# The two heads of a pair put out together, their probability-value matmuls alternating between the two halves of the output partitions

**Profiler page.** The page is one execution under the profiler, slowest core; times in us unless marked ns, Lnnn a source line. Parts: engine busy times, 40 slices in busy tenths (PEclk is TensorE's granted clock), DMA queues, the critical chain, the costliest instruction groups (busy, mean ns, idle before and its releaser), DMA issues.

```text
span 847.5 us, 16157 instructions
## 1 busy us (share of the span) xinstructions
PE 822.3 (97%) x6061; PEld 779.3 (92%) x6061; DVE 376.1 (44%) x731; ACT 291.0 (34%) x911; POOL 157.0 (19%) x178
## 2 busy tenths in 40 slices
PE   8799999999999999999999999999999999999998
PEld 5687777868899999999999999999999999999998
DVE  4478988968641222212222121221215719266380
ACT  3456664746511111111111111111114627265360
POOL 3443452624474000000000000002650000000000
PEclk9589999979999999999999999999999999999999
DMA  6444342420232000000000000000310010100001
GB/s 172 137 142 141 96 140 72 145 87 14 63 99 76 1 1 3 2 1 1 2 2 2 1 1 2 1 1 26 86 40 2 2 56 0 42 14 28 28 0 56
DMA packets 15356, 37.76 MB, mean 45 GB/s; under 512 B 1716, under 2 KB 1832, under 8 KB 15304
## 3 DMA queue, kind: packets, MB, share of 16 engines
q1 hardware_dynamic: 15304, 37.01, 14.2%
HBM read 32.28 MB, written 4.72 MB: 44 GB/s over the span
## 4 chain that ended last, share of the span: by engine, by line
PE 90%; DMA 4%; issue 2%; DVE 1%; POOL 1%; ACT 0%; SPq 0%; DVEq 0%; POOLq 0%
PE ps L407 24%; PE ps L409 24%; PE ps L408 24%; PE ps L425 4%; PE ps L463 4%; DMA vg<-v_grp 3%; PE ps L445 2%; PE ps L466 2%; PE ps L422 2%; DMA stage<-w_slots 2%; PE ps L434 2%; POOL vd L335 1%; PE ps L448 1%; PE ps L552 1%; DVE xq_lo L947 1%
## 5 line engine op out<-in xcount | busy, mean ns | idle before, releaser
L408 PE MATMUL ps<-x_lo,wa_hi 128*128 128x288 f32 x768 | 226.6, 295 | 0.0
L409 PE MATMUL ps<-x_hi,wa_hi 128*128 128x288 f32 x768 | 226.6, 295 | 0.0
L407 PE MATMUL ps<-x_hi,wa_lo 128*128 128x288 f32 x768 | 226.2, 294 | 0.0
L909 DVE SCALAR_TENSOR_TENSOR h_lo<-ps,h_hi 128x288 fp32r<-128x288 f32 x128 | 58.5, 457 | 313.4 <-ACT h_hi L702 313.4
L702 ACT ACTIVATE h_hi<-ps 128x288 fp32r<-128x288 f32 x128 | 52.8, 412 | 341.9 <-PE ps L409 341.9
L407 PE MATMUL ps<-h_hi,wb_lo 128*128 128x288 f32 x512 | 151.1, 295 | 3.7 <-issue 3.7
L408 PE MATMUL ps<-h_lo,wb_hi 128*128 128x288 f32 x512 | 150.6, 294 | 0.0
L409 PE MATMUL ps<-h_hi,wb_hi 128*128 128x288 f32 x512 | 150.5, 294 | 0.0
L407 PEld LDWEIGHTS ps<-x_hi,wa_lo 128*128 128x128 f32 x768 | 144.2, 188 | 0.7 <-issue 0.6
L409 PEld LDWEIGHTS ps<-x_hi,wa_hi 128*128 128x128 f32 x768 | 144.4, 188 | 0.0
L408 PEld LDWEIGHTS ps<-x_lo,wa_hi 128*128 128x128 f32 x768 | 144.1, 188 | 0.0
(11 more groups left out here) (100 smaller groups left out, 1179.2 us busy)
## 6 DMA issues: line engine op xcount, KB each, us to landing
stage<-w_slots SPq DMA_DIRECT2D x48, 256.0 KB, 2.7
qk<-qk_t SPq DMA_DIRECT2D x16, 586.0 KB, 8.8
vw<-v_win SPq DMA_DIRECT2D x16, 305.0 KB
vg<-v_grp SPq DMA_DIRECT2D x16, 288.0 KB
out_t<-ostage SPq DMA_DIRECT2D x16, 288.0 KB, 2.1
hh<-v_mix SPq DMA_DIRECT2D x4, 72.0 KB
um<-u_mix SPq DMA_DIRECT2D x1, 72.5 KB
taps<-conv_w SPq DMA_DIRECT2D x1, 12.0 KB, 6.7
```

The costliest lines, as they stand in the source:

```text
L407: t.matmul(dst, w_lo, a_hi, start=start, stop=False)
L408: t.matmul(dst, w_hi, a_lo, start=False, stop=False)
L409: return t.matmul(dst, w_hi, a_hi, start=False, stop=stop)
L909: v.scalar_tensor_tensor(h_lo[:, m % 4, :], h_ps(m), 0.0, h_hi[:, m % 4, :].bitcast(F32), ALU.max, ALU.subtract).then_inc(hlo_ready, 1)
```

**Timings so far.**

| | before |
|---|---|
| time, median of 3 runs | 852.66 us (852.47 to 859.28) |
| span of the profiled execution | 847.5 us |
| TensorE matmul busy | 822.3 us (97%) |
| VectorE busy | 376.1 us (44%) |
| ScalarE busy | 291.0 us (34%) |
| GpSimd busy | 157.0 us (19%) |
| mean granted TensorE clock | 0.974 |

**Reference program.**

```python
q_d = q.reshape(B, H, Sd, factor, D).mean(axis=3)      # factor 4; k_d, v_d alike
out_d = sm_attn(q_d, k_d, v_d)                          # softmax attention on 144 groups
out_up = np.repeat(out_d, factor, axis=2)
mask = np.abs(pos[:, None] - pos[None, :]) < factor     # band of 7 keys for each query
scores = np.where(mask, scale * np.matmul(q, k.transpose(0, 1, 3, 2)), -1000000000.0)
attn = softmax(scores)
return (out_up + np.matmul(attn, v)).astype(np.float32)
```

**Patch.**

`head_output`, called for each head in steps 3 to 10 of a batch, becomes `pair_output`, called for each pair in steps 4, 6, 8 and 10, after the transposes of the step (in step 10 it comes first). It waits for both heads' probabilities. Its 10 banded and 4 pooled matmuls are the same ones, in another order: for each block the even head's, then the odd head's. `heads_ready` rises by 2 at the end of the pair, in place of by 1 after each head.

```diff
-            def head_output(b, h):
-
-                p, i = h // 2, h % 2
-                rows = slice(HD * i, HD * i + HD)
-                pe.wait_ge(plt_ready, b * HEADS + h + 1)
+            def pair_output(b, p):
+
+                pe.wait_ge(plt_ready, b * HEADS + 2 * p + 2)
                 pe.wait_ge(win_loaded[p], b * 16 + 16)
                 pe.wait_ge(v_pooled, b * PAIRS + p + 1)
-                if h % 2 == 0:
-                    pe.wait_ge(pair_stored, b * PAIRS + p + 1)
+                pe.wait_ge(pair_stored, b * PAIRS + p + 1)
                 for n in range(NBLK):
-                    dst = x_a[rows, n * QB:(n + 1) * QB] if n < 4 else x_b[rows, :]
-                    t.matmul(dst, vw[:, p, n, rows], plt[:, i, n, :], start=True, stop=True,
-                             skip_group_check=True)
+                    for i in range(2):
+                        rows = slice(HD * i, HD * i + HD)
+                        dst = x_a[rows, n * QB:(n + 1) * QB] if n < 4 else x_b[rows, :]
+                        t.matmul(dst, vw[:, p, n, rows], plt[:, i, n, :], start=True, stop=True,
+                                 skip_group_check=True)
                 for k in range(2):
-                    last = t.matmul(x_d[rows, :], vd[:, p, k, rows], pdt[:, i, k, :], start=k == 0,
-                                    stop=k == 1, skip_group_check=True)
-                last.then_inc(heads_ready, 1)
+                    for i in range(2):
+                        rows = slice(HD * i, HD * i + HD)
+                        last = t.matmul(x_d[rows, :], vd[:, p, k, rows], pdt[:, i, k, :], start=k == 0,
+                                        stop=k == 1, skip_group_check=True)
+                last.then_inc(heads_ready, 2)
...
                     if i == HEADS + 2:
-                        head_output(b, i - 3)
+                        pair_output(b, PAIRS - 1)
...
                             transposes(b, i - 2)
-                        head_output(b, i - 3)
+                        if i % 2 == 0:
+                            pair_output(b, (i - 4) // 2)
```

**Outcome.** Run time went up by 0.74%.

The change made the kernel slower: 860.35 us against 854.47 us (medians of 20 runs each; 852.77 to 875.91 and 844.52 to 864.01), ratio 1.0074 with a 95% interval of 1.0042 to 1.0107.

What follows compares the result with a forecast made beforehand. The prediction took gapless TensorE to bound the attention stage, with VectorE close behind and setting the period after the change. Three pairs in each of four batches gave 12 x 0.45 = 5.4 us saved, hence 847.5 us, range 842 to 856.

Steps and rivals of the forecast that it cites:

- The two column halves overlap: Pair's output in the attention stage: heads on alternate column halves run together, about 1.7 us instead of 3.26 us.
- VectorE then sets the period: Period of two heads in the attention stage: VectorE sets about 9.45 us instead of 9.93, 0.5 us per pair.
- The even head's copy waits for the pair, a gap of 0.5 us: Before the waiting scores: copy and exponentials 3.66 us against about 3.3 us of TensorE work, gap inside the freed time.
- At the batch's end nothing is gained, elsewhere nothing is lost: Each batch's last pair waits for head 7's 1 us copy, gain nil; the 630 us behind the attention stage stay.
- the case that the halves do not overlap: Strongest slower case: 0.5 us gap per pair, uncovered 1.6 us per batch end, 866 us; slower by over 1%: 0.11.
- The clock, put at nothing: A lower granted clock in the attention stage's new gaps would push toward slower; no size or separate chance given.
- the forecast's 5.4 us: Total gain in the attention stage: three pairs in each of four batches, 12 x 0.45 us.

**Why the prediction was wrong.**

**The forecast** was 847.5 us and a small gain; measured were 860.35 us against 854.47 us, a small loss. The main cause is the granted TensorE clock. With less work to do, TensorE was granted half clock for 78 us of the profiled execution in place of 44 us, nearly all of it in the attention stage (mean clock there 0.84 against 0.91). With four idle matmuls at a time put back into that stage of the changed kernel, the mean clock there was 0.92 and the last batch's mix was reached 12.5 us earlier.

**The two column halves overlap: right.** The forecast read from a single spot, where one head's last pooled matmuls met the next head's first, that work for different halves of the output partitions runs at the same time, and put a pair at about 1.7 us in place of 3.26 us. Measured are 1.64 us, a factor of 1.99. The Trainium skill, page TensorE: Matmul & The Clock Gate, Part 3 (packing small matmuls), says that small matmuls addressed to different tiles of the array run concurrently; this trace agrees with it, for fp32 matmuls with 122 rows and 64 columns of weights.

**VectorE then sets the period: right.** 9.45 us per pair of heads were forecast, 9.51 us were measured, with VectorE busy for 9.48 us. Only 0.42 us of the freed 1.6 us can reach the time of a period; the rest becomes TensorE idle time.

**The even head's copy waits for the pair, a gap of 0.5 us: mis-sized.** The forecast's own terms, 3.66 us of copy and exponentials against 3.33 us of TensorE work, give 0.33 us. The scores that wait for the exponentials started 0.19 us late in a steady period. The larger pause of the same period, 0.90 us, was for GpSimd's normalised probabilities.

**At the batch's end nothing is gained, elsewhere nothing is lost: wrong in part.** The wait of 1.0 us for head 7's copy came as forecast. Overlooked was the start of a batch: head 0's output used to run while VectorE and GpSimd finished, and without it TensorE stood for some 1.5 us, three times (4.8 us of waits for VectorE in all). With the pair put out together but the heads one after the other, the kernel took 864.0 us against 854.8 us at nearly the same granted clock (0.968 and 0.966): the new order alone costs 9 us. The forecast had priced it only for the case that the halves do not overlap, and there at 14 us.

**The clock, put at nothing: the step that failed.** The forecast named a lower granted clock in the new gaps only as something that would push toward slower, and put no price on it; its sum assumed that TensorE time taken away is time saved or, at worst, idle time without cost. The executions give an estimate of the price, because they differ in clock. A straight line through time against mean granted clock has the same slope in both kernels, 0.62 us for each 0.001 of clock (19 runs of the kernel before, granted 0.958 to 0.984; 20 of the changed one, 0.920 to 0.958), with a scatter of 1.5 us about it. At a clock of 0.958, which both reach, the lines stand at 860.4 us before and 853.0 us after: at equal clock the change is worth 7.5 us. But its median clock is 0.945 against 0.966, and 21 x 0.62 = 13 us are paid for that. 13 - 7.5 = 5.5 us, against the measured 5.9 us; this shows that the lines pass near the medians and is no separate proof. In the two kernels with idle matmuls the slope is 0.78 (eight at a time) and 0.70 (four), by which the same 21 x 0.001 would cost 15 to 16 us. The gain of 7.5 us at equal clock is near the forecast's 5.4 us, and in part by luck: it is made up of a cost and a return that the forecast did not have, as follows.

**The parts together**, by medians and those lines: the order costs 9 us; the alternation on top of it gives some 16 us at equal clock (864 against 848 us at 0.966, a value just beyond the changed kernel's own range of clocks); the clock takes 13 us. That the 16 us are close to 16 pairs x (2.68 - 1.64) us = 16.6 us is not shown to be more than chance, as a steady period gave back only 9.90 - 9.51 = 0.39 us of it; where the rest came back was not traced.

**The clock is a cause, and not just a companion:** this is shown from both sides. Four idle matmuls at a time (and five at the ends of three batches) brought the last batch's mix 12.5 us earlier than in the changed kernel, and brought the whole to 852.2 us, although 10.6 us more than in the kernel before were spent behind that stage. Eight at a time brought the mean clock to 0.973 and the time to 847.8 us, although the period of two heads grew from 9.51 to 10.04 us; but of the 6.0 us between its profiled execution and that of the changed kernel, 3.9 us came from behind the attention stage, where two pauses of up to 1.8 us were absent. And in the kernel before, with its order untouched, leaving out four of the five probability-value blocks of each head took the clock down to 0.900 and the time up to 883.3 us. The Trainium skill, page TensorE: Matmul & The Clock Gate, Part 1 (the clock gate), puts it that "the default state is throttled, and activity releases the throttle". This kernel agrees in part. TensorE comes out of a wait of 7.4 us in the first batch at half clock, and had moments of full clock from 25 to 60 us with the old work (mean 0.68) and none with the new (0.50). But the changed kernel's TensorE was busy without a pause from 55 to 70 us, all at half clock, before the clock rose.

**What stays open.** Whether it is the pauses or the smaller amount of work that loses the clock: with four of five blocks left out, TensorE was idle no longer in the windows from 25 to 96 us than before, and still had 0.50 and 0.67 in place of 0.68 and 1.00. Which place counts, a batch's start, its end or its periods, was not separated either, as the idle matmuls went into all of them. Why the two pauses in the MLP took up to 1.8 us each in the kernel before and the changed one, 4.3 us with four idle matmuls at a time and nothing with eight is not known; totals of kernels that differ by a few microseconds contain this.

**What to carry to other kernels.**

Small matmuls for opposite halves of the output partitions overlapped fully here once they alternated; look for a spot in the trace where two such already meet, it gives the factor before anything is built. Where another engine is close behind TensorE, only the difference to that engine's busy time comes back per period, and the rest becomes pauses in TensorE. Give a relief of TensorE a term for the granted clock, with the spread of the executions of the kernel itself (here 0.62 us for each 0.001 of mean clock). When a relief of TensorE makes a kernel slower, try idle matmuls in its new pauses before giving the relief up, and compare the kernels stage by stage: here four at a time gave the faster attention stage, and eight the shorter total.

**What the runs showed of the hardware that was not expected.**

- Useless work made a kernel faster: 847.8 us with eight idle matmuls of 464 columns in three of four pairs against 860.35 us without, both with the alternation. With four, the last batch's mix began 12.5 us earlier.
- Removing 1.66 us of matmuls per pair made a kernel 28.5 us slower (883.3 us), with a mean granted clock of 0.900 against 0.974 in the profiled executions.
- The alternated fp32 matmuls of 64 columns kept their pace in each half: 28 records in 1.64 us, where 14 took 1.63 us before.
- Identical executions of one kernel ranged over 19 us and more (844.52 to 864.01 us before, 852.77 to 875.91 us after), and most of that follows their mean granted clock (scatter 1.5 us about a line of 0.62 us for each 0.001).
- TensorE can be busy without a pause and stay at half clock: 15.0 us from 55 to 70 us in the changed kernel, and 13.0 us from 132 to 145 us in the one with eight idle matmuls.
